# Routing of a second batch in two parts, a token list with places on partitions, and a gather straight from the ids

### Which function is being tuned?

```python
def _moe_ref(x, expert_emb, tau, w1, w2):            # x: 1536 x 512, from attention, 8 experts
    xn = x / (norm(x) + 1e-06); en = expert_emb / (norm(expert_emb) + 1e-06)
    logits = xn @ en.T / tau
    expert_idx = np.argmax(logits, axis=1)
    probs = exp(logits - logits.max(-1)); probs /= probs.sum(-1) + 1e-09
    for e in range(E):
        mask = expert_idx == e
        h = np.maximum(x[mask] @ w1[e], 0.0)
        out[mask] = gate_w[mask, None] * (h @ w2[e])

def reference(**kw):
    attn_out = _attn_ref(q, k, v, n_sink, window)    # (2, 8, 768, 64): keys in a band of 128, or sinks
    x = attn_out.transpose(0, 2, 1, 3).reshape(1536, 512)
    x = _moe_ref(x, ...)                             # w1: 8 x 512 x 1024, w2: 8 x 1024 x 512
    return _moe2_ref(x, w_in, w_out)                 # 512 -> 2048 -> 512, leaky ReLU between
```

### What does the change do?

The routing steps become functions of a range of tiles, and the second batch's runs inside the attention branch. Its first four tiles are chosen before the last group's attention output is divided, the last two after it, interleaved with the placing of the first four; the counts of the last two go to a bank of their own. The list has places on partitions and all 104 (expert, row) slots as columns, and `ids` is that list itself: `in_row` holds the token number less its place and the padding, and the two batches' lists are added. Block 0 is gathered from the first column of `ids`; for later blocks a table `slot_of`, made after the ids, gives the column, and GpSimd reads it by a register load in each gather and each scatter. The squares of the last two groups move behind the first block's `x_low`.

```diff
-            ids = sb("ids", [P, IDS_W], I32)
+            ids = sb("ids", [P, SLOTS], I32)
+            slot_of = sb("slot_of", [P, AHEAD_W], I32)
+EARLY, LATE, ALL = slice(0, 4), slice(4, QT), slice(0, QT)
 # GpSimd
-            pool.wait_ge(table_done, 1)
             pool.wait_ge(ids_done, 1)
...
             def gather_block(k):
-                if not (isinstance(k, int) and k == 0):
-                    pool.wait_ge(xtr_done, k)
+                slot_k = pool.value_load(slot_of[0:1, bass.ds(k, 1)], min_val=0, max_val=SLOTS - 1)
+                pool.wait_ge(xtr_done, k)
                 pool.tensor_tensor(carry[:, :], zero_i[:, :], zero_i[:, :], ALU.add)
                 pool.drain()
-                pool.tensor_copy(gcopy[:, :], ids[:, k:k + 1] if isinstance(k, int) else ids[:, bass.ds(k, 1)])
+                pool.tensor_copy(gcopy[:, :], ids[:, bass.ds(slot_k, 1)])
                 pool.drain()
-                gather()
+                gather(gcopy[:, 0:1])
             def scatter_block(k):
+                slot_k = pool.value_load(slot_of[0:1, bass.ds(k, 1)], min_val=0, max_val=SLOTS - 1)
...
-            gather_block(0)
+            gather(ids[:, 0:1])
+            pool.wait_ge(table_done, 1)
+            pool.wait_ge(slots_done, 1)
             gather_block(1)
             norms(1)
 # TensorE, at the end of the attention branch
+            def second_batch():
+                pe.wait_ge(oh_done, 2)
+                ranks_seen(rank_ps)
+                ranks(rank_ps, EARLY, True).then_inc(rank_done, 1)
+                ranks_seen(late_ps)
...
+                pe.wait_ge(oh_done, 3)
+                ranks(late_ps, LATE, True).then_inc(rank_done, 1)
+                pe.wait_ge(placed_done, 2 * QT + 2 * EARLY.stop)
+                listed(EARLY, True, False)
+                pe.wait_ge(placed_done, 4 * QT)
+                listed(LATE, False, True).then_inc(rows_done, 1)
 # after the branch
-            ranks(1)
-            listed(1)
-            pe.wait_ge(select_done, 1)
-            pe.matmul(ids_ps, rows_f[0:SLOTS, :], select[0:SLOTS, :],
-                      start=True, stop=True).then_inc(ids_ps_done, 1)
 # VectorE, at the end of the attention branch
-                group_out(GROUPS - 1)
+                second_batch(lambda: group_out(GROUPS - 1))
+            def second_batch(last_group):
+                logit_sums(EARLY)
+                for step in range(5):
+                    dve.drain()
+                    choose(step, EARLY)
+                last_group()
+                logit_sums(LATE)
+                dve.wait_ge(rank_done, 2)
+                for step in range(5):
+                    dve.drain()
+                    choose(step, LATE)
+                    placed(step, 1, EARLY, rank_ps)
+                in_places(early)
+                dve.wait_ge(rank_done, 3)
+                for step in range(4):
+                    placed(step, 1, LATE, late_ps)
+                    if step == 0:
+                        table(0)
+                    else:
+                        in_rows(early[step - 1:step])
+                    dve.drain()
+                placed(4, 1, LATE, late_ps)
+                in_rows(early[3:])
+                in_places(late)
+                dve.drain()
+                in_rows(late)
+                for step in range(1, 3):
+                    table(step)
+                    dve.drain()
+                dve.wait_ge(rows_done, 2)
+                dve.tensor_tensor(ids[:, :], list_ps, list_0[:, :], ALU.add).then_inc(ids_done, 1)
+                for step in range(3, 7):
+                    table(step)
+                    dve.drain()
+                dve.drain().then_inc(table_done, 1)
+                for step in range(5):
+                    slots_of_blocks(step)
+                    dve.drain()
+                dve.drain().then_inc(slots_done, 1)
 # after the branch
-            choose(1)
-            placed(1)
-            slots(1, range(QT))
-            table(6)
...
-            dve.tensor_copy(ids[:, :], ids_f[:, :]).then_inc(ids_done, 1)
-            for g in (GROUPS - 2, GROUPS - 1):
-                squares(xc[:, g % XR, :, :], g % 3, HP - 1)
-            square_sums()
             x_low(0)
+            for g in (GROUPS - 2, GROUPS - 1):
+                squares(xc[:, g % XR, :, :], g % 3, HP - 1)
+            square_sums()
             inverse_norms(1)
             gates(1)
```

More of the change, by code:

```diff
@@ L36 @@
 VT = S + P
-IDS_W = MAXB + N // P + 1
+AHEAD_W = MAXB + N // P + 1
+EARLY, LATE, ALL = slice(0, 4), slice(4, QT), slice(0, QT)
 BIG = 8.0e9
@@ L130, in attn_moe_mlp @@
         pos = s1("pos", [P, QT, E], F32)
-        posr = s1("posr", [P, QT], F32)
-        pos_i = s1("pos_i", [P, QT], I32)
-        slot_i = s1("slot_i", [P, 2, QT], I32)
+        pos_i = s1("pos_i", [P, QT, E], I32)
+        slot_i = s1("slot_i", [P, 2, QT, E], I32)
         slot = s1("slot", [P, 2, QT], F32)
         token = s1("token", [P, B * QT], F32)
+        away = s1("away", [P, QT], F32)
         number = s1("number", [P, P], F32)
         pad = s1("pad", [P, 1], F32)
-        in_row = s1("in_row", [P, QT, P], F32)
+        in_row = s1("in_row", [P, QT, SLOTS], F32)
         in_place = s1("in_place", [P, QT, P], F32)
@@ L147, in attn_moe_mlp @@
         kbase = s1("kbase", [P, E], F32)
[L149 to L158, removed]
+        skipped = s1("skipped", [P, E], F32)
+        later = s1("later", [P, AHEAD_W, E], F32)
+        slot_f = s1("slot_f", [P, AHEAD_W], F32)
+        list_0 = s1("list_0", [P, SLOTS], F32)
         p1.close()
@@ L186, in attn_moe_mlp @@
         s_ps, pT_ps, o_ps = bank[0:4], bank[4:6], bank[6:8]
-        ve_ps, ids_ps = bank[2][:, 300:300 + 2 * E * (QT + 1)], bank[2][:, 420:420 + IDS_W]
+        ve_ps = bank[2][:, 300:300 + 2 * E * (QT + 1)]
         enT_ps, rank_ps = bank[3][:, 300:300 + CD * E], bank[3][:, 300:300 + (QT + 1) * E]
-        list_ps = bank[3][0:SLOTS, 360:360 + P]
+        list_ps = bank[3][:, 360:360 + SLOTS]
+        late_ps = bank[2][:, 420:420 + (QT + 1) * E]
         xT_ps, h_ps, hT_ps, y_ps = bank[0], bank[1:3], bank[3:5], bank[5]
@@ L217, in attn_moe_mlp @@
             sem("placed_done"), sem("rows_done"), sem("x_stored"), sem("pads_stored"))
-        table_done, select_done, ids_ps_done, ids_done = (
-            sem("table_done"), sem("select_done"), sem("ids_ps_done"), sem("ids_done"))
+        table_done, slots_done, ids_done = sem("table_done"), sem("slots_done"), sem("ids_done")
         whi_done, w_out_done = sem("whi_done"), sem("w_out_done")
@@ L414, in _ @@
             pool.iota(token[:, :], [[P, B * QT]], base=-N, channel_multiplier=1, allow_small_or_imprecise_dtypes=True)
-            pool.iota(row_of[:, :], [[-ROWS, E]], base=0, channel_multiplier=1, allow_small_or_imprecise_dtypes=True)
             pool.iota(number[:, :], [[1, P]], base=0, channel_multiplier=0, allow_small_or_imprecise_dtypes=True)
-            pool.iota(pad[:, :], [[0, 1]], base=0, channel_multiplier=1, allow_small_or_imprecise_dtypes=True)
+            pool.iota(pad[:, :], [[0, 1]], base=N, channel_multiplier=1, allow_small_or_imprecise_dtypes=True)
             pool.iota(thr[:, :, :], [[0, E], [P, N // P]], base=0, channel_multiplier=0, allow_small_or_imprecise_dtypes=True)
@@ L470, in _, with gather @@
             pool.wait_ge(x_stored, 16 * GROUPS + X_AHEAD)
-            def gather():
+            def gather(at):
                 pool.indirect_dma_start(
                     out=x_blk[:, :], out_offset=None, in_=x_tokens,
-                    in_offset=bass.IndirectOffsetOnAxis(ap=gcopy[:, 0:1], axis=0)).then_inc(gathered, 16)
+                    in_offset=bass.IndirectOffsetOnAxis(ap=at, axis=0)).then_inc(gathered, 16)
             def scatter():
@@ L496, in scatter_block @@
                 pool.drain()
-                pool.tensor_copy(dcopy[:, :], ids[:, bass.ds(k, 1)])
+                pool.tensor_copy(dcopy[:, :], ids[:, bass.ds(slot_k, 1)])
                 pool.wait_ge(yev_done, k + 2)
@@ L789, in sink_values, with ranks @@
                           start=False, stop=True).then_inc(pvs_done, 1)
[L791 to L799, removed]
+            def ranks(ps, tiles, last):
+                out_ = ps.rearrange("p (i e) -> p i e", e=E)
+                pe.matmul(out_[:, tiles, :], before[:, :], onehot_b[:, tiles, :], start=False, stop=False)
+                for j in range(tiles.start, tiles.stop):
@@ L800, in ranks @@
                     mm = pe.matmul(out_[:, j + 1:, :], ones[:, :],
                                    onehot_b[:, j:j + 1, :].to_broadcast([P, QT - j, E]),
[L802 to L811, removed]
+                                   start=False, stop=(last and j == tiles.stop - 1))
@@ new lines, in ranks, with ranks_seen, listed @@
+                return mm
+            def ranks_seen(ps):
+                pe.matmul(ps.rearrange("p (i e) -> p i e", e=E), ones[:, :],
```

(135 more changed lines are left out.)

28 lines of the change are left out of this document (1 added, 27 removed).

### Where does the old version spend its time?

One profiled execution on the slowest core, in us unless ns is written; L12 is line 12 of the kernel. 1 busy time (PEld: TensorE's weight loads), 2 busy tenths in 40 slices (PEclk: granted clock), 3 DMA queues, 4 the chain that ended last, 5 costly groups with the idle time before them and its releaser, 6 DMA issues.

```text
span 693.0 us, 10452 instructions
## 1 busy us (share of the span) xinstructions
PE 630.4 (91%) x3090; PEld 507.5 (73%) x3091; DVE 312.7 (45%) x814; ACT 288.6 (42%) x590; POOL 141.0 (20%) x218
## 2 busy tenths in 40 slices
PE   1899999997289999999899939999999999999997
PEld 0777767775267887888788827888878888788886
DVE  3256576565559217457617443333342222322222
ACT  1266565465068327548627533333342222322222
POOL 3112111111056226446626430000000000000000
PEclk9999897799589999999999968999999999999999
DMA  7346553342639415374935455000030000100001
GB/s 244 92 153 171 167 157 94 107 113 52 240 93 332 165 48 192 131 267 170 330 107 193 149 187 196 1 0 1 0 122 0 0 0 0 61 0 0 0 0 61
DMA packets 48994, 76.17 MB, mean 110 GB/s; under 512 B 19449, under 2 KB 25593, under 8 KB 48449
## 3 DMA queue, kind: packets, MB, share of 16 engines
q1 hardware_dynamic: 46160, 66.61, 29.3%
q0 software_dynamic: 2800, 9.18, 3.9%
HBM read 64.77 MB, written 11.01 MB: 109 GB/s over the span
## 4 chain that ended last, share of the span: by engine, by line
PE 54%; issue 19%; POOLq 8%; POOL 7%; DVE 7%; DMA 2%; DVEq 2%; ACT 1%; SPq 0%; ACTq 0%
PE bank L909 12%; PE bank L910 12%; PE bank L911 12%; PE bank L741 4%; PE bank L754 3%; POOLq L488 3%; POOL loB L521 3%; PE bank L778 2%; PE bank L718 2%; PE bank L777 2%; POOL x_blk L474 2%; POOLq L496 2%; PE bank L787 1%; DVE p_sb L1097 1%; PE bank L967 1%
## 5 line engine op out<-in xcount | busy, mean ns | idle before, releaser
L1484 DVE TENSOR_TENSOR g_sb<-g_sb,bank 128x512 f32<-128x512 f32 x48 | 33.0, 688 | 145.7 <-ACT g_sb L684 145.7
L684 ACT ACTIVATE g_sb<-bank 128x512 f32<-128x512 f32 x48 | 28.7, 598 | 151.8 <-PE bank L911 151.8
L909 PE MATMUL bank<-yT_hi,hiA 128*128 128x512 f32 x192 | 75.8, 395 | 1.5 <-DVE yT_lo L1472 1.5
L909 PE MATMUL bank<-hiB,gT_hi 128*128 128x512 f32 x192 | 75.4, 393 | 0.5 <-DVE gT_lo L1486 0.3
L910 PE MATMUL bank<-yT_lo,hiA 128*128 128x512 f32 x192 | 75.5, 393 | 0.0
L911 PE MATMUL bank<-yT_hi,loA 128*128 128x512 f32 x192 | 75.4, 393 | 0.0
L911 PE MATMUL bank<-hiB,gT_lo 128*128 128x512 f32 x192 | 74.8, 389 | 0.0
L910 PE MATMUL bank<-loB,gT_hi 128*128 128x512 f32 x192 | 74.7, 389 | 0.0
L1427 DVE TENSOR_TENSOR loB<-raw,hiB 128x512 fp32r<-128x512 f32 x64 | 55.6, 905 | 24.2 <-ACT hiB L614 23.9
L559 ACT ACTIVATE pT<-bank 128x256 f32<-128x256 f32 (+1 forms) x96 | 35.0, 389 | 53.7 <-PE bank L754 52.6
L741 PE MATMUL bank<-k_sb,q_sb 64*128 64x288 f32 (+1 forms) x192 | 39.9, 500 | 11.9 <-issue 11.9
(11 more groups left out here) (220 smaller groups left out, 1251.0 us busy)
## 6 DMA issues: line engine op xcount, KB each, us to landing
raw<-in_w SPq DMA_DIRECT2D x32, 1024.0 KB, 6.4
raw<-in_w_in SPq DMA_DIRECT2D x4, 1024.0 KB, 5.2
raw<-in_w_out SPq DMA_DIRECT2D x4, 1024.0 KB, 9.3
k_sb<-in_kT SPq DMA_DIRECT2D x8, 480.0 KB, 4.3
vT_sb<-in_vT SPq DMA_DIRECT2D x8, 448.0 KB, 4.6
q_sb<-in_qT SPq DMA_DIRECT2D x8, 384.0 KB, 3.5
v_sb<-in_v SPq DMA_DIRECT2D x8, 384.0 KB, 4.5
x_tokens<-xc SPq DMA_DIRECT2D x24, 128.0 KB, 1.8
```

The costliest lines, as they stand in the source:

```text
L909: pe.matmul(ps, lhs_hi, rhs_hi, start=first_, stop=False)
L1484: dve.tensor_tensor(g_sb[f % 2][:, :], g_sb[f % 2][:, :], g_ps[f % 2][:, :], ALU.max).then_inc(leaky_done, 1)
```

### How long did it take before?

| what | us |
|---|---|
| median of three executions (lowest, highest) | 691.08 (689.37, 697.68) |
| the profiled execution's own time | 694.7 |
| its span in the trace | 693.0 |
| TensorE matmuls busy | 630.4 (91%) |
| VectorE busy | 312.7 (45%) |
| ScalarE busy | 288.6 (42%) |
| GpSimd busy | 141.0 (20%) |

### What was expected?

It took the serial bridge between attention and experts, then TensorE behind the gather, as the bound: 7.0 us removed, ReLU slip of about 1 us added, net about 6.3 us less, 684.8 us; 8 in 10 between 680.0 and 690.0.

### Faster or slower?

Slower: a run takes 1.5% more time than it did.

The changed kernel was slower than forecast: median 701.93 us (695.66 to 708.14, four executions) beside 690.23 us (687.17 to 697.68, four), a ratio of 1.0149 with a 95% interval of 1.0090 to 1.0207. The forecast gain of 6.3 us is in neither. The profiled execution took 701.76 us, its span is 699.7 us.

The account below looks back on a forecast made before the run.

Parts of the forecast that it names:

- 7.0 us less: Between the last attention group and the first gather, a 16.9 us stretch with TensorE nearly idle: total time removed, 7.0 us.
- the 2.39 us of issue: VectorE leaving the attention branch before the choice: its 2.39 us of issue now falls behind the ids.
- the steps from the choice to the list: Remaining routing steps, 173.41 to 181.94 us, about 8.5 us: should shrink by some 1.5 us.
- the way from the ids to the gather: Ids to first gather, 1.84 us: about 1 us less, two small GpSimd steps going, the DMA's 0.86 us issue staying.
- time saved before the gather should reach the end nearly whole: Behind the first gather TensorE bounds the expert stage, so the 7.0 us saved ahead should nearly all shorten the kernel.
- may slip by about 1 us: First block: ScalarE's first ReLU, at 197.46 us before, may come about 1 us later because the squares move back.
- The strongest way to the other side: Register loads delay every gather on GpSimd's queue, about 0.9 us in 16 blocks, 14 us, ending at 698 us; no own chance.

Follow-up runs that it names:

- the other kernel with held loads: Changed kernel with the last two groups' squares ahead of the first block's low half and second-expert weight loads held until the first gather landed; ratio 0.9984 (0.9866 to 1.0101).
- the second ratio: The changed kernel, unaltered, measured again against the kernel before in a larger measurement; ratio 1.0021 (0.9979 to 1.0063).

### Why was the prediction wrong?

**The main cause: the time won before the first gather was mostly given back by the gather itself and by the first blocks.** From the last attention group to the first gather the changed kernel takes 10.04 us instead of 16.85. The forecast had 7.0 us less, and 6.81 were measured; in total this step was right, and the 2.39 us of issue no longer stand before the choice. Two of its parts were not: the steps from the choice to the list shrank by 0.6 us (8.53 to 7.93) and not by 1.5, and the way from the ids to the gather by 1.55 us (1.84 to 0.29) and not by 1. That these two misses cancel is luck. Of these 6.8 us, 3.0 to 3.2 went into the gather: 6.39 and 6.63 us in flight in two traces, 3.40 and 3.33 us before. Another 0.98 and 3.70 us went into the first three blocks. Counted from the last attention group the changed kernel ends at 521.73 and 524.42 us, the kernel before at 523.93 and 524.64: from 2.9 us sooner to 0.5 us later. Against the forecast of 6.3 us less, the changed kernel's first trace is 6.7 us longer than the first before; these 13.0 us are, but for 0.2 us, the 6.23 us that attention took longer in it (below), the 3.23 us of the gather and the 3.70 us of the first blocks.

**The step that failed: "time saved before the gather should reach the end nearly whole".** From the first transposes on it holds in the trace that tests it: with the routing put back in one piece behind the branch, the first transposes came 3.49 us later and the end 3.89 us. What was wrong is that the gather was taken to last as long as before. Before, it was issued 1.1 us after the last weight load landed in one trace (185.93 and 184.83 us) and 0.2 us ahead of that landing in the other, and its first 4 KB packet started 1.8 us after the issue, when the loads were over. Issued earlier, it ran beside these loads, and that packet started 3.45 to 3.61 us after the issue. With the loads held until it had landed it was 5.05 us in flight in one kernel and 4.33 us in another, so the loads cost 1.3 to 2.3 us of the 3.0 to 3.3.

The rest, 0.9 to 1.7 us over 3.40, comes with 16 KB instruction packets in the flight. With the loads held, such a packet ran from 187.74 to 189.00 us, and the gather's last two 4 KB packets started at its end, 0.8 us and more after all others; in the other kernel with held loads the last four began at the end of one (185.03 to 186.08 us). Two kernels whose gather met none (before, and the routing behind the branch) had 3.40 and 3.33 us. That the packet holds the last ones up is read from these times; it wasn't tried by taking the packet alone away, and the trace does not say which DMA engine a packet ran on. In the changed kernel itself it is less plain: the gather's last four 4 KB packets run from 190.89 to 191.54 us, one after another, behind a row of weight packets, and in the second trace they end before the 16 KB packet beside them does (187.93 and 188.08 us). What put that row about 1 us behind the other DMA work isn't shown; an earlier 16 KB packet in the same flight may have. Before, the two 16 KB packets nearest to the gather came 17.1 and 10.4 us ahead of its issue; that they come from leaving the attention branch, which the change puts later, is inferred from their times. The Trainium skill, Runtime: NRT & Kernel Launch, Instruction fetch mechanics, says that instructions are refilled in 16 KiB blocks by the sequencer's own DMA queue, and that a taken branch out of what is loaded forces a fetch; the 16,384-byte packets in these traces agree, though others there have 8,192 bytes; that a branch forced them is not shown. The Trainium skill, DMA: Bandwidth & Descriptors, Issuing engines are not separate DMA queues, says that transfers started by different engines share the same 16 DMA engines and interleave, which the 780 weight packets beside the gather's 80 agree with.

**ScalarE's ReLU "may slip by about 1 us".** It did, by 1.03 us (9.03 us after the first transposes instead of 8.00), and with the squares put back it was 8.06. The price was right in one trace (0.98 us over three blocks) and too small in the other, where the blocks took 3.70 us more: there TensorE's clock, at full, fell to 1.2 GHz for 3.4 us after a stretch in which it was busy for 4.60 of 6.80 us, and that block took 1.59 us more than in the other trace; the third block took 1.14 us more at full clock, for a reason that isn't shown.

**The strongest way to the other side, slow register loads, was not what happened.** After the first block, TensorE waited 0.3 us for gathers in all, and from the fourth block to the seventeenth the changed kernel took 166.92 and 167.37 us, the kernel before 167.19 and 167.25. That the first measurement, 701.93 us, came near the 698 us of this rival is chance.

**Most of the difference between the first two traces lies in attention, whose units have the same matmuls, and most of that did not come again.** In the two traces compared first (the ratio was 1.0149), attention's last group comes 6.23 us later after the change; in the two taken later (1.0021), 0.74 us later. The same changed kernel reached it at 175.31 and at 171.96 us. Six of its units took 13.70 us at a granted clock of 1.00 (2.4 GHz) in one trace and 22.70 us at 0.60 in the other, a mixture of the two levels. The forecast's range left out that this clock differs between executions of one kernel: the executions of the kernel before that enter the second ratio ranged from 687.64 to 696.00 us, 8.4 us, more than the gain forecast. The Trainium skill, TensorE: Matmul & The Clock Gate, Part 1, says that the slow clock is the default, that activity releases it, and that its point of release varies between runs of the same kernel. The last agrees: in the two traces of the changed kernel the clock is first recorded to rise at 52.9 and at 26.9 us. That activity alone releases it does not show here, as TensorE was busy throughout the stretch at 0.60.

**What stays open:** whether the change also makes the low clock in attention more frequent. The six traces of the changed kernel and its variants reach the last group at 172.0 to 178.0 us, two of the kernel before at 169.1 and 171.2, the earliest of the eight. With so few, and the clock moving each by several us, neither is shown. But the totals point the same way. The second measurement's interval (0.9979 to 1.0063, or 1.5 us less to 4.4 us more on 692) leaves out the 2.2 to 2.9 us that the trace taken with it gains behind attention; with the second expert's loads held, the interval (1.0000 to 1.0107, or up to 7.4 us more) leaves out a gain of 3.5 to 4.2 us. Both fit a loss of several us in attention that the change itself brings; it isn't shown where that would come from, and so a part of the missing gain has no shown cause.

### What carries over to other kernels?

When a DMA on the critical path is to start earlier, look at what else will be on the DMA engines then: loads that used to be finished, and instruction packets that used to come earlier. Work that is moved off one wait should be checked for who waits for its result next; here the squares fed the ReLU's engine. Where the clock alone moves a kernel by 1%, read a gain of that size from stretches between landmarks in more than one trace, not from the total.

### What was not expected of the hardware?

One instruction packet of 16 KB in a gather's flight took 1.1 to 1.3 us. With no loads beside it, the last two or four of the gather's 64 packets of 4 KB ended up to 1.5 and 0.9 us after the others, and the whole gather took 1.7 and 0.9 us longer than without such a packet. And a stretch of attention in which TensorE is busy throughout, 22.70 of 22.70 us, can still run at a granted clock of 0.60, while the same stretch in another execution has 1.00.
